# Short score tiles of a head pair as one tile, and the TensorE order around it

### Which function is being tuned?

```python
# q, k, v: (4, 8, 576, 64)
scores = 1/sqrt(64) * (q @ k.T) + bias            # bias: (8, 576, 576), one for each head
attn = exp(scores - max) / (sum + 1e-9)
x = (attn @ v).transpose(0, 2, 1, 3).reshape(2304, 512)
noisy = x @ w_gate + log1p(exp(x @ w_noise)) * noise      # 8 experts
top2_w = softmax over the two largest of noisy
out[token] += top2_w[k] * (relu(x[token] @ w1[e]) @ w2[e])   # w1: 512x1024, w2: 1024x512
```

### What does the change do?

- The 64 query rows of the short tiles of two neighbouring heads become one tile: the even head on lanes 0 to 63, the odd head on lanes 64 to 127. A pair of heads is nine tiles (`TP = 9`) instead of ten, 144 in all. Every tile is now 128 lanes wide on every engine.
- The scores of this shared tile are made of the raw fp32 operands (`qraw`, `kraw`), without splitting: four matmuls, one for each head and each half of the keys, each on its own quadrant of the array. The raw operands are kept in four buffers instead of two.
- The bias of the short tiles lies in a block of its own, lanes by head (`bias_short`).
- The pieces are no longer woven into the flips: they stand alone in TensorE's order (`flip_piece`), and go through the banks of the value product (`po`).
- The value product of a pair is four bursts instead of six. The tile after the current one is scored early four times a pair (`early` at every burst).
- The reciprocals are taken five times a pair instead of six; the splits of q and k on GpSimd come in another order.
- At the end of the stage the ranking matmuls (`rank0_ready`) and the last bursts stand in another order, with the last pieces between and behind them.

The core of the diff (the same renaming of tile counts on ScalarE and in the waits is left out):

```diff
@@ -91,7 +91,8 @@
 ALONE = 2
 LATE = 3
-HEADS = ((0, 4), (1, 2), (2, 4))
+HEADS = ((0, 4), (1, 4), (2, 4), (3, 4))
+SOON = 2
 def steps_through(g):
@@ -100,27 +101,67 @@
-TILES = B * H * NU
+TP = 2 * NU - 1
+PAIRS = B * H // 2
+PP = H // 2
+TILES = PAIRS * TP
 LT, ER = 6, 7
-VLAG = NU + LT + 1
-PVAT = ({0: (0, 1), 2: (2,), 4: (3,)}, {0: (4, 0), 2: (1, 2), 4: (3,)})
-TWO_SCORES = (0, 2)
-OLAG = VLAG + max(PVAT[1]) + 1
+PVAT = ({2: (0, 1), 4: (2, 3)}, {6: (4, 0), 0: (1, 2, 3)})
+VLAG = TP + 2
+TWO_SCORES = (0, 2, 4, 6)
+OLAG = (TP + 7, 2 * TP + 1)
 PAIRED = B * H - 2
-GLAG = OLAG + 1
-FOLD = GLAG + (H - 1) * NU + (B - 2) * H * NU + 2
+GLAG = OLAG[1] + 1 + (PP - 1) * TP
+FOLD = GLAG + (B - 2) * PP * TP + 2
+XLAG = (4 * TP - 1, 4 * TP + 5)
+XS = (B - 1) * 4 + 2
 XT = 96
 NX = HALF // XT
 CL = (B - 1) * HALF // P
...
-def banks(t):
-    n, u = divmod(t, NU)
-    return (0, 1) if u < NU - 1 else (n % 2,)
+RAT = {1: 2, 3: 2, 5: 2, 7: 2, 8: 1}
+def place(t):
+    p, r = divmod(t, TP)
+    if r < NU:
+        return 2 * p, r
+    return 2 * p + 1, r - NU
+def both_heads(t):
+    return t % TP == NU - 1
+def last_tile(n):
+    return n // 2 * TP + (TP - 1 if n % 2 else NU - 1)
+def last_split(n):
+    return n // 2 * TP + (TP - 1 if n % 2 else NU - 2)
+def scores_through(t):
+    p, r = divmod(t, TP)
+    return 2 * (t + 1) + 2 * (p + (r >= NU - 1))
+def value_burst(t):
+    p, r = divmod(t, TP)
+    if r in (2, 4):
+        n = 2 * (p - 1)
+    elif r == 6:
+        n = 2 * (p - 1) + 1
+    else:
+        n = 2 * (p - 2) + 1
+    kts = PVAT[n % 2].get(r, ())
+    return (n, kts) if n >= 0 and kts else None
...
@@ -145,13 +186,17 @@
     return slice(n % 2 * D, (n % 2 + 1) * D)
-def piece_with(t):
-    n, u = divmod(t, NU)
-    if u < NU - 1 or n < 5:
-        return None
-    b, at = divmod(n - 5, H)
-    return (b,) + divmod(at, 4)
+def piece_at(half, t):
+    x, r = divmod(t - XLAG[half], TP)
+    return x if x >= 0 and r == 0 and x < XS else None
+def piece_of(half, x):
+    b, at = divmod(x, 4)
+    g, k = divmod(at, 2)
+    return b, g, 2 * k + 1 - half
...
@@ -250,7 +271,9 @@
         wnoise = tmp("wnoise", [P, NT, NE])
         work = tmp("work", [P, ER * S + 2 * (NU + 1) * S + 2736])
         slab = tmp("slab", [P, NU * H * S])
-        bias = slab[:, :].rearrange("p (h u s) -> p u h s", u=NU, h=H)
+        bias = slab[:, 0:(NU - 1) * H * S].rearrange("p (h u s) -> p u h s", u=NU - 1, h=H)
+        spare = slab[:, ((NU - 1) * H + PP) * S:NU * H * S]
+        bias_short = slab[:, (NU - 1) * H * S:((NU - 1) * H + PP) * S].rearrange("p (h s) -> p h s", h=PP)
         EW = S
         E = [work[:, i * EW:(i + 1) * EW] for i in range(ER)]
         PTW = (NU + 1) * S
@@ -264,8 +287,8 @@
         bp = work[:, tables + WIDE:tables + WIDE + GQ * STEPS].rearrange("p (x m) -> p x m", x=GQ)
         ns = [tmp(f"ns{i}", [P, S]) for i in range(2)]
-        qraw = [tmp(f"qraw{i}", [P, S]) for i in range(2)]
-        kraw = [tmp(f"kraw{i}", [P, HALF]) for i in range(2)]
+        qraw = [tmp(f"qraw{i}", [P, S])[:, :] for i in range(2)] + [spare[:, i * S:(i + 1) * S] for i in range(2)]
+        kraw = [tmp(f"kraw{i}", [P, HALF])[:, :] for i in range(2)] + [spare[:, (4 + i) * HALF:(5 + i) * HALF] for i in range(2)]
...
@@ -503,15 +528,16 @@
             sp.dma_start(cst[:, P:C_END], consts[:, P:C_END]).then_inc(tri_loaded, 16)
             def load_qk(n):
-                if n >= 2:
-                    sp.wait_ge(q_split, n - 1)
+                if n >= 4:
+                    sp.wait_ge(q_split, n - 3)
+                    sp.wait_ge(s_ready, scores_through(last_tile(n // 2 * 2 - 4)))
                 for half in range(2):
-                    sp.dma_start(qraw[n % 2][half * D:(half + 1) * D, :], qT[n, :, :]).then_inc(q_loaded[n % 2], 16)
-                if n >= 2:
-                    sp.wait_ge(k_split, n - 1)
+                    sp.dma_start(qraw[n % 4][half * D:(half + 1) * D, :], qT[n, :, :]).then_inc(q_loaded[n % 4], 16)
+                if n >= 4:
+                    sp.wait_ge(k_split, n - 3)
                 for half in range(2):
-                    sp.dma_start(kraw[n % 2][half * D:(half + 1) * D, :], kT[n, :, half * HALF:(half + 1) * HALF])\
-                        .then_inc(k_loaded[n % 2], 16)
+                    sp.dma_start(kraw[n % 4][half * D:(half + 1) * D, :], kT[n, :, half * HALF:(half + 1) * HALF])\
+                        .then_inc(k_loaded[n % 4], 16)
             load_qk(0)
...
@@ -675,7 +703,7 @@
                 if t in ahead or t >= TILES:
                     return
                 ahead.add(t)
-                n, u = divmod(t, NU)
+                n, u = place(t)
                 if u == 0:
                     pe.wait_ge(q_split, n + 1)
                     pe.wait_ge(k_split, n + 1)
@@ -683,6 +711,15 @@
                     pe.wait_ge(ttr_done, t - 1)
                 else:
                     pe.wait_ge(bev_done, GROUPS - 2 + t)
+                if both_heads(t):
+                    for m in (n, n + 1):
+                        pe.wait_ge(q_loaded[m % 4], 32 * (m // 4 + 1))
+                        pe.wait_ge(k_loaded[m % 4], 32 * (m // 4 + 1))
+                    for m in (n, n + 1):
+                        for half in range(2):
+                            nc.tensor.matmul(ps[t % 2][part(m % 2), half, 0:HALF], qraw[m % 4][part(half), u * P:S],
+                                             kraw[m % 4][part(half), :], start=True, stop=True).then_inc(s_ready, 1)
+                    return
                 for i, (qq, kk) in enumerate(((qh, kh), (ql, kh), (qh, kl))):
                     for half in range(2):
                         mm = nc.tensor.matmul(ps[t % 2][:, half, 0:HALF], qq[n % 2][part(half), u * P:(u + 1) * P],
@@ -711,36 +748,23 @@
             def flip(t):
-                n, u = divmod(t, NU)
+                n, u = place(t)
                 pe.wait_ge(norm_done, t + 1)
-                for bank in banks(t):
-                    if uses(bank, ("p", t)):
-                        pe.wait_ge(t_done[bank], uses(bank, ("p", t)))
-                if u < NU - 1:
-                    for kt in range(NU):
-                        for half in range(2):
-                            mm = turn(n, kt, pt[half], E[t % ER][part(half), :], ident[part(half), part(half)])
-                            if kt == NU - 1:
-                                mm.then_inc(t_ready[half], 1)
-                    return
-                steps = iter(())
-                if piece_with(t):
-                    b, g, i = piece_with(t)
-                    bank = 1 - n % 2
-                    pe.wait_ge(ot_done, b * H + (g + 1) * 4)
-                    pe.wait_ge(t_done[bank], uses(bank, ("x", b, g, i)))
-                    steps = piece(b, g, i, pt[bank])
-                moved = None
+                for bank in range(2):
+                    if t:
+                        pe.wait_ge(t_done[bank], t)
                 for kt in range(NU):
-                    mm = turn(n, kt, pt[n % 2], E[t % ER][part(0), :], ident[part(0), part(0)])
-                    if kt == NU - 1:
-                        mm.then_inc(t_ready[n % 2], 1)
-                    if kt < NU - 1:
-                        moved = next(steps, None) or moved
-                for moved in steps:
+                    for half in range(2):
+                        mm = turn(n + half if both_heads(t) else n, kt, pt[half], E[t % ER][part(half), :],
+                                  ident[part(half), part(half)])
+                        if kt == NU - 1:
+                            mm.then_inc(t_ready[half], 1)
+            def flip_piece(half, x, dst):
+                for mm in piece(*piece_of(half, x), dst):
                     pass
-                if moved:
-                    moved.then_inc(t_ready[1 - n % 2], 1)
+                mm.then_inc(xp_ready[half], 1)
             def flip_x(u, bank):
@@ -760,12 +784,17 @@
                 b, h = divmod(n, H)
                 first, last = (NU - 1, NU - 2) if n % 2 else (0, NU - 1)
                 if kts[0] == first:
-                    for t in (n * NU + NU - 2, n * NU + NU - 1):
-                        for bank in banks(t):
-                            pe.wait_ge(t_done[bank], uses(bank, ("p", t)) + 1)
+                    if n % 2:
+                        for bank in range(2):
+                            pe.wait_ge(t_done[bank], last_tile(n) + 1)
+                    else:
+                        pe.wait_ge(t_done[0], last_tile(n) + 1)
+                        pe.wait_ge(t_done[1], last_tile(n))
                     pe.wait_ge(v_loaded[n % 4], 16 * (1 + n % 2) * (n // 4 + 1))
                     if n >= 2:
                         pe.wait_ge(ot_done, n - 1)
+                    if n // 2 >= 3:
+                        pe.wait_ge(xp_done[n % 2], n // 2 - 2)
                     if h == 1 and b:
                         pe.wait_ge(g_done, b)
                     if n == (B - 1) * H + 1:
```

(234 more changed lines are left out.)

106 lines of the change are left out of this document (47 added, 59 removed).

### What did one profiled run look like?

How to read it: one execution, slowest core, us unless ns; L and a number is a source line. 1 busy time by engine, 2 the same in 40 slices (tenths; PEclk the granted TensorE clock), 3 DMA queues, 4 the chain that set the end, 5 groups by cost and what they waited for, 6 DMA issues and landing times.

```text
span 774.0 us, 18777 instructions
## 1 busy us (share of the span) xinstructions
PE 739.0 (95%) x6538; PEld 594.3 (77%) x6538; DVE 506.6 (65%) x1260; ACT 402.7 (52%) x874; POOL 375.6 (49%) x409
## 2 busy tenths in 40 slices
PE   4897999999999999999999999999999999999995
PEld 2335666666667665988898998998998988988984
DVE  6898998899899798895538347347256265274210
ACT  5997888888888897514424133233242242242200
POOL 0007999898898785035733334324424423423412
PEclk9999999999999999999999999999999999999998
DMA  7776444354354365308865764845835925934223
GB/s 162 212 229 165 120 134 108 101 160 111 101 156 118 85 185 195 85 16 266 204 207 98 166 182 95 192 134 108 239 88 95 282 54 107 265 80 70 43 28 41
DMA packets 73961, 106.12 MB, mean 137 GB/s; under 512 B 17184, under 2 KB 46368, under 8 KB 73888
## 3 DMA queue, kind: packets, MB, share of 16 engines
q1 hardware_dynamic: 62592, 82.16, 37.1%
q0 software_dynamic: 10720, 22.72, 16.1%
q10 hardware_dynamic: 576, 0.29, 0.2%
HBM read 66.12 MB, written 20.53 MB: 112 GB/s over the span
## 4 chain that ended last, share of the span: by engine, by line
PE 79%; DMA 4%; DVE 3%; issue 2%; ACT 1%; POOL 1%; POOLq 0%; SPq 0%; DVEq 0%; ACTq 0%
PE ps L869 26%; PE po L886 25%; PE po L779 10%; PE ps L688 8%; PE pt L710 8%; DMA out_rows<-ys,iscat 3%; DMA wraw<-in_mw 1%; PE pt L702 1%; DVE ohlo L1175 1%; DVE hT L1208 0%; DMA xg<-x_rows,rowi 0%; DVE wlo L1083 0%; PE po L755 0%; ACT work L1478 0%; POOL work L1717 0%
## 5 line engine op out<-in xcount | busy, mean ns | idle before, releaser
L886 PE MATMUL po<-whi,hT 128*128 128x512 f32 (+1 forms) x640 | 157.1, 394 | 1.0 <-ACT hT L1578 0.9
L869 PE MATMUL ps<-xT,whi 128*128 128x310 f32 (+1 forms) x960 | 156.5, 304 | 0.5 <-ACT xT L1626 0.5
L1770 POOL DMA_INDIRECT out_rows<-ys,iscat x35 | 65.6, 1873 | 165.5 <-DMA out_rows<-ys,iscat 100.8
L869 PEld LDWEIGHTS ps<-xT,whi 128*128 128x128 f32 x960 | 142.0, 189 | 1.4 <-issue 0.7
L886 PEld LDWEIGHTS po<-whi,hT 128*128 128x128 f32 (+1 forms) x640 | 119.3, 188 | 28.7 <-issue 1.1
L1382 DVE SCALAR_TENSOR_TENSOR hT<-ps,hT 128x310 fp32r<-128x310 f32 x112 | 53.8, 481 | 132.0 <-ACT hT L1644 132.0
L1644 ACT ACTIVATE hT<-ps 128x310 fp32r<-128x310 f32 x112 | 48.2, 431 | 162.6 <-PE ps L869 162.6
L1717 POOL TENSOR_SCALAR work<-work,rcp 128x576 f32<-128x576 f32 (+1 forms) x160 | 117.5, 746 | 31.1 <-DVE rcp L1064 30.8
L1478 ACT ACTIVATE work<-ns,nmax 128x576 f32<-128x576 f32 (+1 forms) x160 | 122.9, 768 | 3.2 <-DVE nmax L1051 3.1
L1051 DVE CUSTOM_DVE_ANT_0 ns<-ps,slab 128x576 f32<-128x576 f32 (+1 forms) x160 | 119.8, 750 | 6.1 <-PE ps L688 5.0
L710 PEld LDWEIGHTS pt<-cst,work 64*128 64x128 f32 (+1 forms) x1440 | 65.7, 136 | 48.6 <-issue 29.9
(11 more groups left out here) (184 smaller groups left out, 1017.4 us busy)
## 6 DMA issues: line engine op xcount, KB each, us to landing
wraw<-in_mw SPq DMA_DIRECT2D x40, 512.0 KB, 9.5
wraw<-in_mw SPq DMA_DIRECT2D x96, 128.0 KB, 4.5
slab<-work SPq DMA_DIRECT2D x33, 288.0 KB, 3.7
qraw<-in_qT SPq DMA_DIRECT2D x64, 144.0 KB, 2.9
xgb<-xg SPq DMA_DIRECT2D x120, 64.0 KB
out_rows<-zeros SPq DMA_DIRECT2D x32, 152.0 KB
kraw<-in_kT SPq DMA_DIRECT2D x64, 72.0 KB, 2.5
x_rows<-xnat SPq DMA_DIRECT2D x8, 576.0 KB, 4.6
```

The lines of the kernel that those rows point to most:

```text
L869: mm = nc.tensor.matmul(ps[n % 4 // 2][:, n % 2, 0:w], w1s[i][pw][:, c, f * P:(f + 1) * P], x[px][:, c, :], start=j == 0 and c == 0, stop= ...
L886: mm = nc.tensor.matmul(po[0:m, (i + t) % 2, :], hT[px][:, at:at + m], w2s[i][pw][:, c, :], start=j == 0 and c == 0, stop=j == 2 and c == ...
L1770: nc.gpsimd.indirect_dma_start(out=out, out_offset=bass.IndirectOffsetOnAxis(ap=index, axis=0), in_=ys[i][:, :], in_offset=None, compute_o ...
```

### How long did it take before?

| what | before |
|---|---|
| time, median of 3 runs | 773.32 us (772.9 to 773.43) |
| profiled execution, its own time | 775.86 us |
| its span | 774.0 us |
| TensorE matmul busy | 739.0 us, 95% of the span |
| VectorE / ScalarE / GpSimd busy | 506.6 / 402.7 / 375.6 us |
| granted TensorE clock, mean | 0.993 of full speed |
| L1051 VectorE, scores + bias, a tile of 128x576 or 64x576 | 750 ns mean, 160 of them |
| L1478 ScalarE, exponential of a tile | 768 ns mean, 160 |
| L1717 GpSimd, scaling of a tile | 746 ns mean, 160 |
| from 60 to 260 us: PE / DVE / ACT / POOL busy | 193.91 / 176.25 / 172.12 / 175.21 us of 200 |

### Faster or slower?

The edit cost 4.0% of the run time.

The changed kernel takes 806.15 us (median of 4 runs, 804.27 to 808.21) against 773.38 us before: ratio 1.0399, 95% interval 1.0368 to 1.0429 (the two medians alone give 1.0424, inside that interval). Its profiled execution has a span of 804.8 us and a mean granted clock of 0.971 (before: 774.0 us and 0.993).

The account below looks back on a forecast made before the run. TensorE's own chain was taken as the bound: about 0.55 us saved a pair times 15.5 pairs, 8.5 us, perhaps 1.5 more from waits, less 1 to 1.5 at the end, giving 764.5 us, range 757 to 772.

Parts of the forecast that it names:

- The step that failed: Attention stage: TensorE's own chain sets the pace at 14.31 to 14.74 us a pair; other engines have over 1.2 us left.
- The counter-case of the prediction: Short tile: quadrants don't overlap, over 1.2 us; GpSimd's splits bunched behind it delay flips; about 777 us; slower given 0.09.
- Value bursts in four instead of six: TensorE's value product: bursts fall from 5.44 to about 5.1 us, 0.3 us less a pair.
- The raw short tile in quadrants: TensorE's short scores: four full-precision matmuls at an estimated 0.64 us replace two tiles of 0.42, 0.2 us less a pair.
- the counter-case in which they didn't: Shared short tile's scores: quadrants don't overlap, tile costs over 1.2 us; with flips waiting, about 777 us; slower given 0.09.
- The end of the stage: Behind the last scores: ranking matmuls later behind a longer value burst, two pieces more left; plus 1 to 1.5 us.
- a smaller load on the other engines: VectorE, ScalarE, GpSimd: one tile in ten fewer, about 0.75 us of each, removes waits; perhaps 1.5 us more saved.

### Why was the prediction wrong: the next pair's split stood behind a scaling that waits?

**The main cause.** The prediction took the length of TensorE's own work as the pace, because TensorE was busy in nearly all of a pair, and forecast 764.5 us. The kernel took 806.15. In its new order GpSimd makes the low parts of q and k of the next even head, for which TensorE's first scores of a pair wait, only behind the scaling of the fifth tile of the pair; this scaling waits for a reciprocal taken together with the sixth tile's, which VectorE takes behind the eighth tile. So a loop closed from the scores of one pair to the first scores of the next, and TensorE stood still for 1.6 us fourteen times (21.9 us). With the low parts one scaling earlier and nothing else different the kernel took 775.3 us, 0.9994 (0.9978 to 1.0011) of the kernel before: the whole loss, within that interval, is this one place in GpSimd's order. With the low parts where the change put them, but the reciprocal of the fifth tile taken alone and a tile earlier, the waits were 0.4 to 1.0 us and the kernel took 782.4. The converse holds: low parts placed late in the kernel before, with none of the other changes, made it 821.8 us (one run), with waits of 2.3 us.

**The step that failed** is the first, that only the sum of TensorE's blocks counts, as the other engines have over 1.2 us a pair left. Idle time says how much work an engine could still take, not when a given result comes. The three queues with idle time each still served their instructions in order, and what TensorE needed stood last in a row behind a wait: 0.8 us idle for the reciprocal, 0.74 us scaling, 1.41 us low part of q, 0.79 us low part of k. The diff had it all: the order of `norm`, `qlow` and the group of reciprocals. The counter-case of the prediction named the bunched splits, but as a wait of the flips and at 777 us; it was the scores that waited, and the time rose by 32.8 us where that case had less than 4.

**The clock was not in the sum.** Taking the waits away gave 30.8 us back (806.15 to 775.32, beside which the kernel before took 775.70); 14 x 1.6 = 22 us of it are the waits themselves, some 9 us are left. Two pairs of the changed kernel show both parts: from 157.00 to 172.71 us a pair took 15.71 us at full clock, 1.66 us more than the 14.05 us of such a pair without the loop, and the next one, 172.71 to 189.44, took 16.73, another 1.02 us. In the latter the granted clock was 0.50 of full speed, the lower of the two levels, 1.2 GHz, from 174 to 177 us, right behind a stretch in which TensorE was busy for 1.39 of 3 us:

```profile
171.00:174.00 3.00, 1.39 (x27) 1.23 (x24) 1.53 (x5) 1.66 (x6) 2.33 (x3) 0.99 0.51 142
174.00:177.00 3.00, 3.00 (x15) 1.23 (x12) 1.74 (x9) 1.19 (x3) 2.46 (x4) 0.50 0.75 209
```

A value burst that takes 1.61 us at full clock took 3.08 us there. The mean clock fell from 0.993 to 0.971; without the waits it was 0.986 with the same matmuls, and with waits put into the kernel before it was 0.977 with the old ones. So the dips follow the waits, not the new matmuls. Not every wait was followed by one: in the 12 us behind each of the fourteen waits the mean clock was 0.86 nine times and 1.00 five times. Nine times the 1.02 us of the pair above would be 9.2 us, an estimate, which fits what is left. The Trainium skill, page "TensorE: Matmul & The Clock Gate", section "HAM oscillation — how this bites in real kernels", describes such a pattern in a kernel that waits some 3 to 5 us for a DMA between groups of matmuls: the clock drops again at each wait, so that the cost is paid many times instead of once. The traces here agree in part: the waits were shorter, 1.6 us, and only nine of fourteen were followed by a dip.

**What was right, or right but for size.** Without the loop a pair took 14.36 us against 14.79 before, measured over eight pairs: 0.43 us saved, where the prediction had 0.55. Its terms:

- Value bursts in four instead of six: they were put at 5.1 us a pair and took 1.61 + 1.12 + 1.12 + 1.28 = 5.13.
- The raw short tile in quadrants was put at 0.64 us and took 0.65, against the 0.84 us that the prediction had for two split ones. The quadrants do overlap: the counter-case in which they didn't was wrong. The Trainium skill says so too (same page, section "Part 3: Packing small matmuls — row/col tiling": matmuls at different places of the array run at the same time), and the trace agrees: eight records of 428 ns in 0.65 us.
- The end of the stage was put at 1 to 1.5 us more and took 2.0 us more: from VectorE's copy of the gate's logits of the third batch to its first one-hot, which closes the stage, the kernel without the loop took 46.3 us, the one before 44.3. VectorE waits 2.54 us there for the ranking matmuls; with GpSimd's list constants moved a pair earlier the time was the same within the noise, and TensorE waited 0.85 us at the head of the last pair instead.
- The 1.5 us that a smaller load on the other engines was to save in waits did not show: from 80 to 320 us the waits of TensorE's matmuls came to 3.2 us in the kernel before and to 5.9 in the one without the loop.
- The start of the stage was not in the sum at all. ScalarE waited 3.9 us for k of head 3 in the kernel without the loop, TensorE stood behind it, and the clock from 60 to 80 us was 0.69 (before: 0.91). With those loads ahead of the first loads of v the kernel took 772.6 us, 0.9953 (0.9936 to 0.9970) of the kernel before.

So of the 8.5 us that the prediction hoped for, eight pairs in the middle show 3.4 us (0.43 x 8). In the kernel without the loop the first batch still ended 3.1 us later than before (140.6 us against 137.5), though its pairs should have made it earlier, and the end took 2 us more. The best kernel measured here, the one with the loads moved, is 0.5% faster than the one before, not the 1.1% of the forecast.

**What stays open.** In the changed kernel the first batch ends 10.1 us later than before; how much of this is the loop's first waits and how much the load of head 3 was not taken apart. Nor was a kernel run in which the ranking matmuls stand where they were.

### What carries over to other kernels?

When a change reorders a helper engine, follow each result that the bottleneck needs back through that engine's queue in order, instruction by instruction, to the last thing that it waits for, and compare this with the moment of need; busy shares don't show it. A product for the next group belongs ahead of any instruction that waits on the current group's late results: one place in the queue was worth 31 us of 806 here. And price a wait of TensorE that recurs at more than its length: here 1.6 us cost about 2.3 us a time (16.68 less 14.36 us a pair, over eight pairs), as the clock fell behind most of them.

### What did the runs show of the hardware that I had not expected?

TensorE's clock went to half speed behind waits of only 1.6 us: 0.50 from 174 to 177 us behind a wait that ended at 172.71, while behind the equal wait that ended at 189.44 it stayed full (1.00 from 189.40 to 193.70 us). How busy TensorE was just before doesn't tell the two apart: in the 3 us that ended with the wait it was busy for 1.39 us in the first case and for 1.42 in the second, and for 1.39 ahead of 140.71 us, where a wait ended with no dip behind it. With waits of 0.4 to 1.0 us the mean clock was 0.986, as high as with none, and over 100 to 260 us it was full in both.
